# First products of an attention and two-MLP kernel, taken by token column and set between the opening's last units

**Profile.** The page is one execution under the profiler, slowest core; times in us unless marked ns, Lnnn a source line. Parts: engine busy times, 40 slices in busy tenths (PEclk is TensorE's granted clock), DMA queues, the critical chain, the costliest instruction groups (busy, mean ns, idle before and its releaser), DMA issues.

```text
span 944.3 us, 17013 instructions
## 1 busy us (share of the span) xinstructions
PE 930.3 (99%) x6294; PEld 861.2 (91%) x6294; DVE 624.0 (66%) x1296; ACT 473.3 (50%) x944; POOL 185.3 (20%) x267
## 2 busy tenths in 40 slices
PE   6999999999999999999999999999999999999998
PEld 4899988888888888888899999999999999999998
DVE  6677786566656667546657566758576758664757
ACT  6787775577556766533334334434243524334232
POOL 4244333333134133333433000000000000000000
PEclk9999999999999999999999999999999999999999
DMA  9869879767948836946784297666896666967663
GB/s 228 216 215 303 212 228 316 188 199 207 299 155 241 242 108 203 316 129 225 255 306 132 113 339 262 236 246 238 289 358 246 251 226 246 324 253 265 226 246 135
DMA packets 147042, 222.37 MB, mean 235 GB/s; under 512 B 80656, under 2 KB 101648, under 8 KB 144656
## 3 DMA queue, kind: packets, MB, share of 16 engines
q1 hardware_dynamic: 130016, 170.42, 55.2%
q0 software_dynamic: 15200, 50.34, 16.7%
q10 hardware_dynamic: 1744, 0.52, 0.2%
HBM read 178.78 MB, written 42.47 MB: 234 GB/s over the span
## 4 chain that ended last, share of the span: by engine, by line
PE 96%; DVE 0%; issue 0%; ACT 0%; DVEq 0%
PE ps L653 16%; PE ps L655 15%; PE ps L654 15%; PE ps L774 14%; PE ps L772 14%; PE ps L773 14%; PE ps L645 2%; PE ps L610 2%; PE ps L621 1%; PE ps L596 1%; PE ps L597 1%; DVE probs_a L1107 0%; ACT probs_a L845 0%; DVE acc L1343 0%; DVE row_inv L1103 0%
## 5 line engine op out<-in xcount | busy, mean ns | idle before, releaser
L653 PE MATMUL ps<-x_hi,gv_hi 128*128 128x512 f32 (+1 forms) x480 | 178.6, 372 | 0.6 <-DVE gv_lo L1134 0.6
L655 PE MATMUL ps<-x_hi,gv_lo 128*128 128x512 f32 (+1 forms) x480 | 176.6, 368 | 0.0
L654 PE MATMUL ps<-x_lo,gv_hi 128*128 128x512 f32 (+1 forms) x480 | 176.4, 367 | 0.0
L772 PE MATMUL ps<-xc,wc 128*128 128x384 f32 x504 | 170.3, 338 | 0.0
L773 PE MATMUL ps<-xc,wc 128*128 128x384 f32 x504 | 170.2, 338 | 0.0
L774 PE MATMUL ps<-xc,wc 128*128 128x384 f32 x504 | 170.2, 338 | 0.0
L1247 DVE TENSOR_TENSOR tt<-ps,tt 128x384 f32<-128x384 f32 x108 | 59.2, 556 | 83.5 <-PE ps L774 83.1
L233 POOL DMA_DIRECT2D w_raw<-in_moe_w_gate x60 | 45.6, 761 | 324.8 <-DVE wo_lo L1141 317.4
L774 PE MATMUL ps<-wc,hc_lo 128*128 128x256 f32 x378 | 106.9, 283 | 0.0
L772 PE MATMUL ps<-wc,hc_hi 128*128 128x256 f32 x378 | 106.9, 283 | 0.0
L773 PE MATMUL ps<-wc,hc_hi 128*128 128x256 f32 x378 | 106.9, 283 | 0.0
(11 more groups left out here) (107 smaller groups left out, 1676.0 us busy)
## 6 DMA issues: line engine op xcount, KB each, us to landing
wc<-wprep SPq DMA_DIRECT2D x54, 1024.0 KB, 7.0
wc<-wprep SPq DMA_DIRECT2D x54, 768.0 KB, 5.7
wprep<-p_out SPq DMA_DIRECT2D x18, 1792.0 KB, 7.3
w_raw<-in_moe_w_gate POOLq DMA_DIRECT2D x60, 256.0 KB, 3.7
w_raw<-in_moe_w_val POOLq DMA_DIRECT2D x60, 256.0 KB, 4.1
w_raw<-in_moe_w_out POOLq DMA_DIRECT2D x60, 256.0 KB, 4.1
v_nat<-in_v SPq DMA_DIRECT2D x58, 128.0 KB, 5.9
q_nat<-in_q SPq DMA_DIRECT2D x48, 96.0 KB, 5.1
```

Of the source, the lines that this page charges most:

```text
L653: pe.matmul(dst, w_h, m_h, start=first, stop=False)
L654: pe.matmul(dst, w_h, m_l, start=False, stop=False)
L655: return pe.matmul(dst, w_l, m_h, start=False, stop=last)
L772: pe.matmul(dst, s_h, m_h, start=opens, stop=False, skip_group_check=True)
```

**Timings so far.**

- median of 3 runs: 947.08 us (946.82 to 947.54)
- profiled execution: 946.17 us, of it span 944.3 us
- TensorE busy: 930.3 us (99%)
- VectorE busy: 624.0 us (66%)
- ScalarE busy: 473.3 us (50%)
- GpSimd busy: 185.3 us (20%)
- weight loads of TensorE busy: 861.2 us (91%)

**Task.**

```python
def _attn_ref(q, k, v):                       # (4, 8, 576, 64) each
    scores = scale * np.matmul(q, k.transpose(0, 1, 3, 2))
    mask = (rel >= 0) & (rel < 64)            # a window of 64 keys
    ...
    attn = np.exp(scores)
    attn = attn / (np.sum(attn, axis=-1, keepdims=True) + 1e-09)
    return np.matmul(attn, v)
...
x = attn_out.transpose(0, 2, 1, 3).reshape(2304, 512)
gate = 1.0 / (1.0 + np.exp(-(x @ w_gate)))    # first MLP, 512 -> 1536 -> 512
x = (gate * (x @ w_val)) @ w_out
return ((x @ w_a) * (x @ w_b)) @ w_out2       # second MLP, same sizes
```

**Patch.** The first products go by token column and tile pair: `up_first(col, pair, side)` does two tiles for 192 tokens, and waits only for its own piece of split weights (`first_lo`) and its own double's `mixed_lo`. The eight such groups take the place of the opening's `up_tiles` and of step 0's in the chunk. Two of them stand ahead of mix 2, two ahead of mix 3, and the rest behind it. The fill of double 4 goes behind mix 2, into banks 2 and 3, and waits for these alone; its score goes behind the first group of column 1. ScalarE and VectorE get other orders to suit, with the high part of step 0's output weights ahead. In step 1 the output products come ahead of the turn of double 4; later steps keep their order.

```diff
@@ -186,7 +186,7 @@
         turned, turned_out = sem("turned"), sem("turned_out")
         mixed, mixed_hi, mixed_lo = sem("mixed"), sem("mixed_hi"), sem("mixed_lo")
 
-        gv_hi_ready, gv_lo_ready = sem("gv_hi_ready"), sem("gv_lo_ready")
+        gv_hi_ready, gv_lo_ready, first_lo = sem("gv_hi_ready"), sem("gv_lo_ready"), sem("first_lo")
         wo_hi_ready, wo_lo_ready = sem("wo_hi_ready"), sem("wo_lo_ready")
         gated, gate_ready, valued = sem("gated"), sem("gate_ready"), sem("valued")
         hid_ready, h_hi_ready, h_lo_ready = sem("hid_ready"), sem("h_hi_ready"), sem("h_lo_ready")
@@ -352,7 +352,7 @@
                     self.v, self.v_in, self.v_loads = v_second[:, n % V_BUFS, :, :], v_second_in[n % V_BUFS], 1
                 self.slot = n % 2
                 self.early = early
-                self.fill_bank = n % 2 * 2 if early else ATT_BANK
+                self.fill_bank = n % 2 * 2 if early else 2 if n == FIRST_DOUBLES else ATT_BANK
                 self.score_bank = GATE_BANK if early else ATT_BANK
                 self.probs = probs_b if early and n % 2 else probs_a
                 self.turned = turned_b if early and n % 2 else probs_t
@@ -583,7 +583,10 @@
             def fill(d):
 
                 pe.wait_ge(qk_in[d.qk_buf], QK_IN * d.qk_loads)
-                if not d.early:
+                if d.n == FIRST_DOUBLES:
+                    pe.wait_ge(unfilled, d.n)
+                    pe.wait_ge(k_copied, d.n)
+                elif not d.early:
                     pe.wait_ge(turned_out, 2 * d.n)
                 elif d.n >= 2:
                     pe.wait_ge(unfilled, d.n - 1)
@@ -601,7 +604,9 @@
 
                 pe.wait_ge(unfilled, d.n + 1)
                 pe.wait_ge(k_copied, d.n + 1)
-                if d.early and d.n >= 1:
+                if not d.early:
+                    pe.wait_ge(turned_out, 2 * d.n)
+                elif d.n >= 1:
                     pe.wait_ge(maxed, 2 * d.n)
                 for i in range(UB):
                     for p in range(2):
@@ -654,25 +659,40 @@
                 pe.matmul(dst, w_h, m_l, start=False, stop=False)
                 return pe.matmul(dst, w_l, m_h, start=False, stop=last)
 
-            def up_tiles(s, f, side, x_off, w, tiles):
-
+            def up_first(col, pair, side):
+
+
+
+                if side == 1 and pair == 1:
+                    pe.wait_ge(gv_lo_ready, 1)
+                else:
+                    pe.wait_ge(first_lo, 2 * side + pair + 1)
+                pe.wait_ge(mixed_lo, 2 * col + pair + 1)
+                pe.wait_ge(maxed, 2 * FIRST_DOUBLES)
+                at = RING_AT + col * UQ
+                for t in (2 * pair, 2 * pair + 1):
+                    cols = slice((side * KT + t) * P, (side * KT + t + 1) * P)
+                    mm = three_products(bank((GATE_BANK, VALUE_BANK)[side], col * UQ, (col + 1) * UQ),
+                                        gv_hi[:, 0, cols], gv_lo[:, 0, cols],
+                                        x_hi[:, t, at:at + UQ], x_lo[:, t, at:at + UQ],
+                                        col == 0 and t == 0, col == FIRST_COLS - 1 and t == KT - 1)
+                if col == FIRST_COLS - 1 and pair == 1:
+                    mm.then_inc((gated, valued)[side], 1)
+
+            def up(s, f, side, x_off, w, mixes=None):
+
+                if mixes:
+                    pe.wait_ge(mixed_lo, mixes)
                 pe.wait_ge(gv_hi_ready, s + 1)
                 pe.wait_ge(gv_lo_ready, s + 1)
                 pe.wait_ge((gate_ready, hid_ready)[side], s)
                 dst = bank((GATE_BANK, VALUE_BANK)[side], 0, w)
-                for t in tiles:
+                for t in range(KT):
                     cols = slice((side * KT + t) * P, (side * KT + t + 1) * P)
                     mm = three_products(dst, gv_hi[:, f % 2, cols], gv_lo[:, f % 2, cols],
                                         x_hi[:, t, bass.ds(x_off, w)], x_lo[:, t, bass.ds(x_off, w)],
                                         t == 0, t == KT - 1)
-                if t == KT - 1:
-                    mm.then_inc((gated, valued)[side], 1)
-
-            def up(s, f, side, x_off, w, mixes=None):
-
-                if mixes:
-                    pe.wait_ge(mixed_lo, mixes)
-                up_tiles(s, f, side, x_off, w, range(2, KT) if s == 0 else range(KT))
+                mm.then_inc((gated, valued)[side], 1)
 
             def down(c, s, f, w):
 
@@ -699,23 +719,28 @@
                         pe.wait_ge(mixed_lo, doubles_before(c))
                         if d and s > 0:
                             fill(d)
-                    up(s, f, 0, x_off, w, mixes)
+                    if s > 0:
+                        up(s, f, 0, x_off, w, mixes)
                     mixes = None
-                    if d:
-                        score(d) if f == 0 and s > 0 else fill(d)
-                    up(s, f, 1, x_off, w)
-                    if d and (f > 0 or s == 0):
+                    if d and s > 0:
+                        score(d) if f == 0 else fill(d)
+                    if s > 0:
+                        up(s, f, 1, x_off, w)
+                    if d and f > 0:
                         score(d)
                     if to_mix:
                         mix(to_mix, s + 1)
                         mixes = to_mix.n + 1
                         to_mix = None
+                    if to_turn and s > 1:
+                        turn(to_turn)
+                    if f:
+                        down(c, s - 1, f - 1, w)
+                    if to_turn and s == 1:
+                        turn(to_turn)
                     if to_turn:
-                        turn(to_turn)
                         to_mix = to_turn
                     to_turn = d
-                    if f:
-                        down(c, s - 1, f - 1, w)
                 if to_mix:
                     mix(to_mix, s + 1)
                 down(c, s, f, w)
@@ -820,14 +845,20 @@
             turn_unit(first[2], 0)
             mix(first[1])
             turn_unit(first[2], 1)
+            up_first(0, 0, 0)
+            up_first(0, 0, 1)
+            mix(first[2])
+            fill(Double(FIRST_DOUBLES))
             turn_unit(first[3], 0)
             turn_unit(first[3], 1)
-            mix(first[2])
+            up_first(0, 1, 0)
+            up_first(0, 1, 1)
             mix(first[3])
-            pe.wait_ge(mixed_lo, 3)
-            pe.wait_ge(maxed, 2 * FIRST_DOUBLES)
-            for side in range(2):
-                up_tiles(0, 0, side, RING_AT, WIDTHS[0], range(2))
+            up_first(1, 0, 0)
+            score(Double(FIRST_DOUBLES))
+            up_first(1, 1, 0)
+            up_first(1, 0, 1)
+            up_first(1, 1, 1)
 
             for c in range(CHUNKS):
                 chunk(c, (start_of(c) + RING_AT) % RING)
@@ -929,9 +960,10 @@
                         copy_k(d)
                     if f + 1 < STEPS or c < CHUNKS - 1:
                         split_gv(c, f + 1)
-                    split_wo(s, f)
+                    if s > 0:
+                        split_wo(s, f)
                     open_gate(s, w)
-                    if d and (f > 0 or s == 0):
+                    if d and f > 0:
                         copy_k(d)
                     if to_mix:
                         mix_hi(to_mix)
@@ -1049,26 +1081,28 @@
             copy_k(first[1])
             exps(first[0], 1)
             copy_k(first[2])
+            turned_copy_unit(first[0], 0)
             exps(first[1], 0)
             exps(first[1], 1)
+            turned_copy_unit(first[0], 1)
             copy_k(first[3])
-            turned_copy_unit(first[0], 0)
-            turned_copy_unit(first[0], 1)
             exps(first[2], 0)
+            exps(first[2], 1)
             turned_copy_unit(first[1], 0)
-            exps(first[2], 1)
             turned_copy_unit(first[1], 1)
+            mix_hi(first[0])
+            turned_copy_unit(first[2], 0)
             exps(first[3], 0)
-            exps(first[3], 1)
-            turned_copy_unit(first[2], 0)
-            mix_hi(first[0])
             turned_copy_unit(first[2], 1)
             mix_hi(first[1])
+            exps(first[3], 1)
+            act.wait_ge(gv_hi_ready, 1)
+            split_wo(0, 0)
             turned_copy_unit(first[3], 0)
             turned_copy_unit(first[3], 1)
             mix_hi(first[2])
+            copy_k(Double(FIRST_DOUBLES))
             mix_hi(first[3])
-            act.wait_ge(gv_hi_ready, 1)
 
             for c in range(CHUNKS):
                 chunk(c)
@@ -1133,8 +1167,7 @@
                 dve.wait_ge(gv_hi_ready, 1)
                 d = dve.tensor_tensor(gv_lo[:, 0, cols], w_raw[:, 0, cols], gv_hi[:, 0, cols].bitcast(F32),
                                       ALU.subtract)
-                if i == 3:
-                    d.then_inc(gv_lo_ready, 1)
+                d.then_inc(gv_lo_ready if i == 3 else first_lo, 1)
 
             def split_wo(s, f):
```

(11 more changed lines are left out.)

**After the run.** The edit hardly moved the run time (-0.18%).

The changed kernel takes 945.24 us (median of 22 runs, 944.35 to 945.91), the kernel before 946.72 in the runs beside them (22 runs, 945.68 to 947.87). The ratio is 0.9982, 95% interval 0.9976 to 0.9988, or 1.5 us faster (0.18%). Forecast were 0.9 us (0.1%) and a median of 946.2, with 945.7 to 946.7 as the range of its own case and 944.8 to 947.1 over all cases. Two later groups of runs gave 0.9985 (0.9977 to 0.9994) and 0.9986 (0.9977 to 0.9995).

What follows compares the result with a forecast made beforehand. TensorE bounds the kernel (96% of the span), the vector engines its opening. TensorE's work summed from 25.25 to 39.93 us, 0.85 earlier, rounded to 0.9: execution 946.17 to 945.3, plus 0.91 for the median, 946.2; range 944.8 to 947.1.

Steps and rivals of the forecast that it cites:

- its own case: Whole kernel: the forecast as told, gain 0.9 us, 0.105 to 0.119 us a narrow product; chance 0.54.
- The sum: Opening, TensorE's work alone added up from 25.25 us, through double 4's fill, to 39.93, 0.85 earlier than before.
- the milestone: Start of step 2's first product, 40.78 us before; its shift was taken as the change of the whole time.
- changes of kind: TensorE passing from one kind of work to another in the opening: 0.08 us each.
- A narrow product: Step 0's first products at 192 columns: 0.1125 us each, near the load pace; 48 add 1.2 us of TensorE work.
- The first rival: Step 0's narrow products go at the columns' pace, 0.090 us each: gain 1.7 us, median 945.4; chance 0.17.
- the second rival: Each narrow group's start costs 0.1 us extra, at six groups: gain 0.3 us, median 946.8; chance 0.12.
- The anchor: Opening: double 4's last k transfer lands at 25.2 us, and TensorE waits 0.2 us for it before the fill.
- The start of the first half: Opening: the first narrow product on TensorE starts at 22.7 us, VectorE's twelve jobs taking no longer than before.
- the swap: Step 1, output products ahead of double 4's turn: TensorE's stall of 0.52 us goes.
- The us-for-us price of a late transfer: Double 4's k landing later costs 1 us per us; over 0.2% slower from 28.0; chance 0.06.
- ScalarE's chain: Mix 3 to gate 1: 10.1 us, ready some 0.8 before TensorE needs it; rival that it holds the milestone, chance 0.07.

Runs made afterwards that it cites:

- the wide and narrow forms: Changed kernel with step 0's first products all behind mix 3: as 24 of 384 columns, 945.85 us, ratio 0.9991; as 48 of 192 columns, 947.05 us, ratio 1.0001.
- The narrow form: Changed kernel with step 0's first products as 48 of 192 columns, all behind mix 3: 947.05 us, ratio 1.0001 to the kernel before.

**Why the prediction was right, point by point.**

**The sum held in its size, in part by luck.** It gave the milestone 0.85 earlier. Three profiles against three give 0.76, but the first pair alone gives 0.52, and two of the kernel before's three milestones had the clock's fall in them, which the sum did not know. Its start was wrong by 0.78 (the fill at 26.03 for 25.25) and its rest by 0.45 the other way: 14.68 (25.25 to 39.93) against 14.23 (26.03 to 40.26). The turn of double 4 took 0.57 for 0.79, the score between its two narrow groups 0.92 with its changes of kind (30.40 to 31.32) for 1.05, mix 3 0.95 (28.71 to 29.66) for 1.05, the fill with the turns of double 3 1.29 for 1.39, and the products of 384 columns 0.07 less in all; the narrow products with the first ones of their runs took 0.2 more.

**The median lies below the forecast's own range.** It is 945.24, for 946.2 with a range of 945.7 to 946.7. Of the 0.96 between them 0.36 is the reference, which the later runs put at 946.72 and not at 947.08, and 0.58 is the gain, 1.48 for 0.9. The forecast had this region for the case that columns set the pace, and they did not.

**A narrow product.** Taken at 0.1125, measured 0.112 in the profile. The 24 wide made 48 narrow cost 1.05 us in the profiles and 1.2 in the medians, where the prediction has 1.2. The first rival, columns setting the pace, is refuted by the wide and narrow forms side by side. The Trainium skill's rule for the load (TensorE: Matmul & The Clock Gate, "LDWEIGHTS (loading the stationary operand)") is the one that these rows agree with. The extra start of each group, the second rival, is 0.05 to 0.09 in the changed kernel's rows (29.66 to 29.86 is 0.20 for 0.11) and only where another kind of work comes ahead, which the sum had as changes of kind.

**The anchor was the step that failed.** "It is the anchor of the sum" was said of double 4's k transfer, with a landing at 25.2. It landed at 24.5 and TensorE came for it at 26.03. The start of the first half had been taken at 22.7; it was 23.70, 23.58 and 23.34. Two things stand in the first profile between these. The slow pace of the opening put the mask of double 1 0.28 later (12.86 for 12.58). And the twelve jobs of VectorE took 9.85 for the 9.07 that the prediction carried over from the kernel before: it put the meeting with GpSimd's cast at nothing. All three profiles of the changed kernel have it (9.85, 9.90, 9.69), while in the kernel before's three the cast waited in two (1.41, 1.26) and no job of VectorE was more than 0.2 longer. Still, which of the two waits is not fixed by the order: without the swap, in the same opening, the cast waited (1.45) and the jobs took 9.13, and the kernel before with the swap had the multiply of 1.24. So VectorE's chain set the time, and not the transfer. The us-for-us price of a late transfer was the right mechanism with too low a price once the wait is long, since the clock falls as well.

**The swap.** It was taken to end a stall of 0.52. Taken out of the changed kernel it costs a wait of 0.67, 1.0 from mix 3 to the milestone, and 0.9 in the medians; alone it gives 0.8 in the medians (0.6 by the ratio), with an interval that reaches to nothing. That the cover of output products holds was right: they start at 37.60, and the low hidden part was there at 35.91 (35.35 and 0.56 long).

**ScalarE's chain.** The sum left 0.8 of room in front of the milestone. It was 0.24. The chain itself was right to 0.14. Its start was 0.04 from mix 3's end, as taken, but TensorE needed 0.4 less behind mix 3 than in the sum (28.82 to 40.26 is 11.44, for 39.93 less 28.07 or 11.86). By this small room the chain is the next bound of the milestone; no run here tests it.

**What stays open.** The medians moved by 1.5 us and the milestones by 0.76. Profiled executions of the kernel before, 946.17, 946.18 and 946.33, lie below its median of 946.8, and those of the changed one, 945.84, 945.99 and 946.01, above its median of 945.3. The fall of the clock explains little of it. Where a run's mean granted clock reads 1.000, the medians are 946.84 (43 runs of the kernel before) and 945.48 (28 of the changed one), still 1.4 apart. Where it reads 0.998 they are 947.12 (34 runs) and 945.12 (14); the runs of the kernel before above 947.25 are all among these. And behind the milestone the changed kernel's profiles lose something. Against the first profile of the kernel before, its three are 0.43, 0.53 and 0.78 ahead at 539 us, and 0.36, 0.24 and 0.16 ahead at 569. The third shows it as a wait in the first products of the second MLP, in the list of waits of TensorE behind 41 us:

```profile
PE ps L797 <- DMA wc<-wprep: 0.4, 1, 0.4
```

The prediction named one later wait, at 120 us, and no place where the gain would be given back. Here is one. SyncE's transfer of those weights was issued at 551.46 in that profile, at 549.90 in the first of the kernel before; both wait on SyncE's queue behind a store's landing. The narrow form, which was slower than before, lost there as well (0.28 between 539 and 569 us), so it does not follow from being early. Whether unprofiled executions have it less, and whether that is the other 0.7 us, no run here tells.

**What to carry to other kernels.**

Cutting products narrower to start them earlier has a price that is read from the start-to-start of two weight loads, not from the columns: where its columns take less time than its load, a product costs its load. Count this price only for the products behind the milestone, and compare it with how much sooner the last input is there. And where several engines run nearly level, look for the next one under the path that is summed; here three of them (a transfer, VectorE's chain and ScalarE's with its table loads) were within 1.5 us of the bound. Take the parts of a change out one at a time as well: here moving one turn behind the output products gave more than half of what the medians gained.

**What the runs showed of the hardware that I had not expected.**

**VectorE and GpSimd held each other off for a whole instruction.** A multiply with both operands in SBUF (128x384) takes 0.56 us alone. Started just behind GpSimd's cast (18.33 and 18.30) it took 1.42. In the profile before the same cast ran over a multiply that had started first (18.80) and took 1.41 in place of 1.03:

```profile
18.86 1.41 POOL L416 CAST gv_hi<-w_raw 128x1024 fp32r<-128x1024 f32 x1 [2.88 <-DMA w_raw<-in_moe_w_out]
```

The Trainium skill (GPSIMD Engine Reference, "8. Key points") says that the two share their SBUF interfaces and that contention comes with VectorE's instructions that have two inputs in SBUF or run in a 2-port mode; the rows of the multiplies agree. In them the one that came first kept the other out. The operation on 128x3 numbers that took 1.00 has one tensor as input; no row tells its mode. With the cast in four pieces no multiply was longer than 0.68.

**The clock fell behind short stops too.** After 3.46 us without work TensorE's granted clock fell to 0.50 for some 3 us, and only after it had begun again (the window from 28 to 30 reads 1.00). But in two of three profiles of the kernel before it fell as well, for as long, behind stops of at most 0.93 us (22.59) between 20 and 24 us, and in one of the changed kernel without the swap, from 17 to 21 us. The changed kernel's own opening has stops of 0.70, 0.94 and 0.95 ahead of its first narrow product, and its three profiles read 1.00 in every window of the first 60 us. So the length of one stop alone does not tell whether the clock falls, and what does is not shown here.
